# Token sums moved in time, a copy on ScalarE moved by one product, and rows gathered in three parts instead of four

### What is the reference?

```python
x = attention(q, k, v, g_q, g_k)              # rmsnorm of q and k, softmax; (1792, 768) tokens
logits = (x / |x|) @ (emb / |emb|).T / tau    # 8 experts
e = argmax(logits); gate = softmax(logits)[e]
for e in range(8):                            # one expert per token
    y[mask] = gate * (relu(x[mask] @ w1[e]) @ w2[e])      # 768 -> 1024 -> 768
out = (sigmoid(y @ w_gate) * (y @ w_val)) @ w_out         # 768 -> 1536 -> 768
```

### Which lines change?

- T4 of part 0 is formed in the experts' last job with the other three, into a buffer made of slot 3 of the two halves of `quads` and a new tile `spare`, instead of the pad of `Y`. VectorE's write of slot 3 in the first group waits for all 21 low splits.
- T1 and T3 of part 1 wait for two finished output tiles of chunk 0.
- ScalarE's copy of a group's first bank comes after the three high splits of the same step in chunk 0.
- A job's rows come in 3 gathers of 98 lines instead of 4 of 73: T is 294, index columns have 112 entries instead of 80, and the slot table has 168 columns instead of 224. VectorE scales gathers 0 and 2, ScalarE gather 1; TensorE turns 3 blocks per 128 columns of the model instead of 4.

The core of the diff; what is left out follows from the constants or adapts the operands' form:

```diff
...
 KD = DM // 128
-T = 292
+T = 294
+GATHERS = 3
 TS = 256
...
 ROW = DM + 1
-LINES = T // 4
-ROWS = 80
+LINES = T // GATHERS
+ROWS = 112
 EARLY = (B - 1) * NT
-CHUNKS = 28
+CHUNKS = 7 * GATHERS
 SLOTS = E * CHUNKS
...
 
-    for a in range(4):
+    for a in range(GATHERS):
         nc.gpsimd.indirect_dma_start(out=c.xr[:, a, :], out_offset=None, in_=x_rows[:, :],
...
 
+def blocks(x):
+
+    return [x[:, k, :, :] for k in range(3)]
+
+
 def sums_of_tokens(c, part):
...
     pad = c.Y[:, :, N:N + HT // 2].rearrange("p (k h) t -> p k h t", h=2)
-    T1, T4 = (high, pad) if part == 0 else (pad, high)
-    return T1, low, quarter(c.Y, part, 1, 0), T4
+    if part:
+        return blocks(pad), blocks(low), blocks(quarter(c.Y, part, 1, 0)), blocks(high)
+    spare = [by_halves(x)[:, 0, :, :] for x in (c.tmp[:, 0, 3:4, :], c.tmp[:, 1, 3:4, :], c.spare[:, :, :])]
+    return blocks(high), blocks(low), blocks(quarter(c.Y, part, 1, 0)), spare
 
...
 
-    B11, B12, B21, B22 = (quarter(c.Y, part, t, k) for k in range(2) for t in range(2))
+    B11, B12, B21, B22 = (blocks(quarter(c.Y, part, t, k)) for k in range(2) for t in range(2))
     T1, T2, T3, T4 = sums_of_tokens(c, part)
...
             pool.wait_ge(c.t_sum, token_sum_count(part, of, k))
-        nc.gpsimd.tensor_tensor(out[:, k, :, :], a[:, k, :, :], b[:, k, :, :], ALU.subtract).then_inc(c.t_sum, 1)
+        nc.gpsimd.tensor_tensor(out[k], a[k], b[k], ALU.subtract).then_inc(c.t_sum, 1)
 
...
             pool.sem_inc(x_asked, 1)
-            for which in (1, 3, 2):
+            for which in T_ORDER:
                 token_sums(nc, c, pool, 0, which)
...
             def scale(j):
-                for a in (0, 2):
-                    act.wait_ge(c.x_got[a], 16 * (j + 1))
-                    nc.scalar.activation(xr[0:R, a, 0:DM], xr[0:R, a, 0:DM], ACT.Copy,
-                                         scale=xr[0:R, a, DM:ROW]).then_inc(gated_act, 1)
+                act.wait_ge(c.x_got[1], 16 * (j + 1))
+                nc.scalar.activation(xr[0:R, 1, 0:DM], xr[0:R, 1, 0:DM], ACT.Copy,
+                                     scale=xr[0:R, 1, DM:ROW]).then_inc(gated_act, 1)
 
...
             def scale(j):
-                for a in (1, 3):
+                for a in (0, 2):
                     scale_rows(j, a)
 
-            scale_rows(0, 1)
+            scale_rows(0, 0)
             for f in range(2):
                 w1_split(0, f)
-            scale_rows(0, 3)
+            scale_rows(0, 2)
             for kd in range(KD):
...
                 if kd == 0:
-                    pe.wait_ge(gated_act, 2 * (j + 1))
+                    pe.wait_ge(gated_act, j + 1)
                     pe.wait_ge(gated_dve, 2 * (j + 1))
...
                 bank = tx[kd % TX]
-                for r in range(4):
+                for r in range(GATHERS):
                     last = nc.tensor.transpose(bank[:, r * R:(r + 1) * R], xr[0:R, r, kd * 128:(kd + 1) * 128],
...
                             sigmoid(P, 3)
-                        if q == 0:
-                            keep(P, gate, n)
                         if chunk == 0 and gi == 0 and q < 4:
...
                                 b_split(0, B_ORDER[0][q + 3], k)
+                        if q == 0:
+                            keep(P, gate, n)
                         if q == 4:
...
                 dve.wait_ge(summed, 7 * group + 1)
+                if group == 0:
+                    dve.wait_ge(b_lo, 21)
                 slot = tmp[:, group % 2, :, :]
...
 
-            token_sums(nc, c, pool, 0, 4)
             for chunk in range(6):
...
                     pool.wait_ge(b_lo, 21)
+                    pool.wait_ge(o_done, 2)
                     token_sums(nc, c, pool, 1, 1)
...
             c.tmp = sb("quads", [128, 2, 4, HT])
+            c.spare = sb("spare", [128, 1, HT])
             experts(nc, c, w1, w2, w_l2, w_sums, x_rows, table_of_slots, ids)
...
```

More of the change, by code:

```diff
@@ L759, in finish @@
                 dve.wait_ge(r.mapped, 1)
-                nc.vector.tensor_copy(c.index[:, :], sc[0][0:ROWS, 1, 0:4]).then_inc(c.first_index, 1)
+                nc.vector.tensor_copy(c.index[:, :], sc[0][0:ROWS, 1, 0:GATHERS]).then_inc(c.first_index, 1)
                 nc.vector.tensor_copy(c.indices[:, :], sc[0][0:ROWS, 1, 0:SLOTS]).then_inc(c.all_indices, 1)
@@ L1185, in experts @@
 def experts(nc, c, w1, w2, w_l2, w_sums, x_rows, table_of_slots, ids):
-    R = T // 4
+    R = LINES
     F1, F2 = FE // 128, KD
@@ L1243, in column_of @@
         def column_of(eng, j):
-            return eng.value_load(c.table[0:1, bass.ds(j + 3 * (J + 1), 1)], min_val=0, max_val=SLOTS - 4)
+            return eng.value_load(c.table[0:1, bass.ds(j + 3 * (J + 1), 1)], min_val=0, max_val=SLOTS - GATHERS)
         def jobs(eng, wait):
@@ L1336, in store_ids @@
                 nc.gpsimd.dma_start(ids[bass.ds(s, T), :].rearrange("(a l) o -> a (l o)", l=LINES),
-                                    table_of_slots[bass.ds(slot, 4), :]).then_inc(ids_out, 16)
+                                    table_of_slots[bass.ds(slot, GATHERS), :]).then_inc(ids_out, 16)
             for ring in range(2):
@@ L1351, in _ @@
                 pool.wait_ge(h_done, SPLIT + F1 * j + 1)
-                nc.gpsimd.tensor_copy(c.index[:, :], c.indices[:, bass.ds(column_of(pool, j + 1), 4)]).then_inc(index_in, 1)
+                nc.gpsimd.tensor_copy(c.index[:, :], c.indices[:, bass.ds(column_of(pool, j + 1), GATHERS)]).then_inc(index_in, 1)
                 pool.wait_ge(index_in, j + 1)
@@ L1445, in job_table @@
                                                     in1=c.base[:, :], op0=ALU.mult, op1=ALU.add))
-                only(nc.vector.scalar_tensor_tensor(out=c.vals[:, 3, :], in0=c.jstart[:, :], scalar=-4.0,
+                only(nc.vector.scalar_tensor_tensor(out=c.vals[:, 3, :], in0=c.jstart[:, :], scalar=-float(GATHERS),
                                                     in1=c.vals[:, 3, :], op0=ALU.mult, op1=ALU.add))
@@ L1455, in job_table @@
                 chain(nc.vector.tensor_reduce(c.tablef[:, 0:4, :], c.owned[:, :, :, :], AX.X, ALU.add))
-                only(nc.vector.scalar_tensor_tensor(out=c.tablef[:, 3, :], in0=c.jnum[:, :, 0], scalar=4.0,
+                only(nc.vector.scalar_tensor_tensor(out=c.tablef[:, 3, :], in0=c.jnum[:, :, 0], scalar=float(GATHERS),
                                                     in1=c.tablef[:, 3, :], op0=ALU.mult, op1=ALU.add))
@@ L1567, in _ @@
             pe.wait_ge(tokens_out, 1)
-            for a in range(4):
-                pe.wait_ge((gated_act, gated_dve)[a % 2], a // 2 + 1)
+            for a in range(GATHERS):
+                pe.wait_ge((gated_dve, gated_act)[a % 2], a // 2 + 1)
                 for kd in range(KD):
@@ L1572, in _ @@
                                                c.ident[0:R, 0:R])
-                    if a == 3:
+                    if a == GATHERS - 1:
                         last.then_inc(x_turned, 1)
@@ L1629, in B_source @@
             if i in (0, 1, 5):
-                return quarter(c.Y, part, *{0: (0, 0), 1: (0, 1), 5: (1, 1)}[i])
+                return blocks(quarter(c.Y, part, *{0: (0, 0), 1: (0, 1), 5: (1, 1)}[i]))
             return sums_of_tokens(c, part)[{4: 0, 2: 1, 3: 2, 6: 3}[i]]
@@ L1736, in b_split @@
                     act.wait_ge(c.t_sum, token_sum_count(part, {4: 1, 2: 2, 3: 3, 6: 4}[i], k))
-                nc.scalar.activation(BH[:, i, k, :].rearrange("p (h t) -> p h t", h=2), B_source(part, i)[:, k, :, :], ACT.Copy).then_inc(b_hi, 1)
+                nc.scalar.activation(BH[:, i, k, :].rearrange("p (h t) -> p h t", h=2), B_source(part, i)[k], ACT.Copy).then_inc(b_hi, 1)
             for i in B_ORDER[0][0:3]:
@@ L1844, in b_split @@
                 dve.wait_ge(b_hi, done_b[0])
-                nc.vector.tensor_tensor(BL[:, i, k, :].rearrange("p (h t) -> p h t", h=2), B_source(part, i)[:, k, :, :],
+                nc.vector.tensor_tensor(BL[:, i, k, :].rearrange("p (h t) -> p h t", h=2), B_source(part, i)[k],
                                         BH[:, i, k, :].bitcast(F32).rearrange("p (h t) -> p h t", h=2),
@@ L2041, in build @@
             c.W1L = far("W1L", [128, 2, KD, 128], F32R)
-            c.xr = far("xr", [ROWS, 4, ROW])
+            c.xr = far("xr", [ROWS, GATHERS, ROW])
             c.raw0 = far("raw0", [128, 2, DM])
             c.Sb = far("Sb", [128, 4, 384])
-            c.index = far("index", [ROWS, 4], U32)
+            c.index = far("index", [ROWS, GATHERS], U32)
             c.indices = far("indices", [ROWS, SLOTS], U32)
@@ L2069, in build @@
             c.w1_lo = sem_("w1_lo")
-            c.x_got = [sem_(f"x_got{a}") for a in range(4)]
+            c.x_got = [sem_(f"x_got{a}") for a in range(GATHERS)]
             c.x_written = [sem_(f"x_written{i}") for i in range(2)]
```

### Where does the old version spend its time?

The page is one execution under the profiler, slowest core; times in us unless marked ns, Lnnn a source line. Parts: engine busy times, 40 slices in busy tenths (PEclk is TensorE's granted clock), DMA queues, the critical chain, the costliest instruction groups (busy, mean ns, idle before and its releaser), DMA issues. The chain is left out here.

```text
span 1157.4 us, 22063 instructions
## 1 busy us (share of the span) xinstructions
PE 1107.3 (96%) x7366; PEld 977.7 (84%) x7367; DVE 785.6 (68%) x1416; ACT 605.3 (52%) x1423; POOL 379.6 (33%) x372
## 2 busy tenths in 40 slices
PE   7999999999959899999999898999999999999997
PEld 6566666766649899999999798999999999999997
DVE  5788878898676555565466896475569675574672
ACT  4777777777626555566566652242345343341441
POOL 7698888888431110111013403000003012010002
PEclk8999999999969999999999898999999999999999
DMA  4255564543427666887687342142241334331312
GB/s 124 87 152 150 167 200 140 149 118 104 130 67 195 164 188 175 214 213 188 162 212 199 94 131 75 43 129 76 78 115 55 101 105 151 109 103 48 110 42 96
DMA packets 207981, 149.20 MB, mean 129 GB/s; under 512 B 12648, under 2 KB 203752, under 8 KB 207920
## 3 DMA queue, kind: packets, MB, share of 16 engines
q1 hardware_dynamic: 203968, 133.80, 42.2%
q0 software_dynamic: 3712, 14.38, 4.3%
q10 hardware_dynamic: 240, 0.23, 0.1%
HBM read 127.85 MB, written 20.53 MB: 128 GB/s over the span
## 5 line engine op out<-in xcount | busy, mean ns | idle before, releaser
L1975 PE MATMUL qb<-BH,l_WH 128*128 128x448 f32 x504 | 186.8, 371 | 3.1 <-DVE BL L1845 3.0
L1977 PE MATMUL qb<-BH,l_WL 128*128 128x448 f32 x504 | 186.3, 370 | 0.0
L1976 PE MATMUL qb<-BL,l_WH 128*128 128x448 f32 x504 | 186.3, 370 | 0.0
L1682 ACT ACTIVATE l_WH<-stream 128x384 fp32r<-128x384 f32 x209 | 100.6, 515 | 131.0 <-PE ob L1998 106.1
L1916 POOL TENSOR_TENSOR quads<-quads 128x448 f32<-128x448 f32 x24 | 30.7, 1278 | 388.4 <-DVE quads L1786 388.4
L1786 DVE TENSOR_TENSOR quads<-qb,quads 128x448 f32<-128x448 f32 x168 | 100.2, 620 | 66.9 <-PE qb L1977 66.8
L1782 DVE TENSOR_TENSOR l_WL<-stream,l_WH 128x384 fp32r<-128x384 f32 x209 | 122.7, 605 | 20.4 <-ACT l_WH L1682 20.4
L790 ACT ACTIVATE PR<-sc,negmax 112x448 f32<-112x448 f32 x192 | 121.8, 657 | 1.2 <-DVE negmax L532 1.1
L1996 PE MATMUL ob<-l_WH,GH 128*128 128x384 f32 x336 | 114.0, 339 | 4.1 <-DVE GL L1837 3.5
L1532 PE MATMUL hb<-XH,W1H 128*128 128x256 f32 (+1 forms) x384 | 111.7, 291 | 4.4 <-issue 4.0
L1997 PE MATMUL ob<-l_WL,GH 128*128 128x384 f32 x336 | 113.4, 337 | 0.0
(11 more groups left out here) (249 smaller groups left out, 2564.6 us busy)
## 6 DMA issues: line engine op xcount, KB each, us to landing
raw<-in_moe_w_dram SPq DMA_DIRECT2D x68, 384.0 KB, 5.4
stream<-in_moe_w_dram SPq DMA_DIRECT2D x48, 512.0 KB, 4.7
stream<-w_sums SPq DMA_DIRECT2D x92, 192.0 KB, 2.5
w_sums<-Sb SPq DMA_DIRECT2D x12, 768.0 KB, 6.4
stream<-in_moe_w_out_dram SPq DMA_DIRECT2D x48, 192.0 KB, 2.4
stream<-in_moe_w_val_dram SPq DMA_DIRECT2D x36, 192.0 KB, 2.7
stream<-in_moe_w_gate_dram SPq DMA_DIRECT2D x33, 192.0 KB, 2.6
raw<-in_q_dram SPq DMA_DIRECT2D x24, 224.0 KB, 3.3
```

The costliest lines, as they stand in the source:

```text
L1975: nc.tensor.matmul(bank, wh, bh, start=(k == 0), stop=False)
L1976: nc.tensor.matmul(bank, wh, bl, start=False, stop=False)
L1977: mm = nc.tensor.matmul(bank, wl, bh, start=False, stop=(k == 2))
```

### How long did it take before?

| what | value |
|---|---|
| median time | 1168.18 us |
| the profiled execution, its span | 1158.91 us, 1157.4 us |
| TensorE, VectorE, ScalarE, GpSimd busy in the span | 1107.3, 785.6, 605.3, 379.6 us |
| granted clock of TensorE, mean of the span | 0.98 |
| entry to layer 2, 651 to 655 and 655 to 659 us: granted clock | 0.79, 0.50 |
| end of chunk 0, 710 to 714 and 714 to 718 us: granted clock | 1.00, 0.59 |
| same two stretches, TensorE busy | 2.37, 2.14 us of 4 each |
| ScalarE's wait before its first bank copy (to 658.89 us), ended by VectorE's low splits | 3.60 us |
| expert matmul on 256 columns, on 292 columns, mean | 290, 306 ns |
| slot table matmuls in routing, 112x224, x32 | 8.0 us busy |

### Faster or slower?

Change in run time: -1.1%.

| | before | after |
|---|---|---|
| median | 1168.69 us (4 runs, 1168.06 to 1170.84) | 1156.99 us (4 runs, 1155.25 to 1158.97) |
| ratio, 95% interval | | 0.9891, 0.9870 to 0.9912 |
| profiled execution, its span | 1158.91, 1157.4 us | 1155.25, 1153.8 us |

The interval means 10.3 to 15.2 us less. The two profiled executions are only 3.6 us apart: that of before is 9.3 us shorter than the kernel's first median, that of after 1.7 us shorter than its own. So the two profiles show only 3.6 of the 11.7 us. The first gap stood in the table before the change.

A forecast was written before the change was run, and what follows sets the result against it. The prediction took TensorE to bound the kernel almost everywhere (1107 of 1157 us busy), so its idle and half-clock time counts. Terms 6 + 1.3 made about 7 us less: 1161.2 us, range 1158.2 to 1165.5, faster 0.90.

The forecast's parts named there:

- The end of chunk 0: Holding part 1's token sums until two output tiles are done removes TensorE's 3.49 us wait and most slow clock: 6 us.
- copies of the output tiles: After the end of chunk 0, the moved sums slow these copies, but they have four banks of room; no size given.
- The entry to layer 2: Fourth sum formed in the last job leaves the first low splits alone; about 1.3 us gained.
- first product 0.5 us sooner: At layer 2's start, TensorE's first product, which waited 2.59 us, comes 0.5 us earlier with the splits left alone.
- second gap: At layer 2's start, the gap behind TensorE's first product closes; with the earlier product, about 1.3 us.
- the half clock stays: At layer 2's start, barrier and ScalarE's first copies stay, so a gap near 2 us and half clock after it stay.
- slower case: Fourth sum stretches VectorE's last splits past the barrier and moved sums starve output banks: near 1171 us, chance 0.04.
- The gathers: In the experts' jobs, three gathers for four are about even; smaller slot table may save 0.5 us in routing.
- The turns: In each job, 18 turns of 98 columns replace 24 of 73; they look bound by columns, so about even.
- the two more columns of the long jobs: In the experts' long jobs, two more columns cost 0.5 us.

The follow-up runs named there:

- second trace of the kernel before: The kernel before, run again with no edit to get another trace: 1169.37 us, a single execution.

### Why the prediction had the direction right and the size too small

**The main cause, measured.** The kernel went from 1168.69 to 1156.99 us (ratio 0.9891, 0.9870 to 0.9912) by two gains of about equal size. The moves of the token sums alone gave 0.9948, the three gathers alone 0.9946. The gain of the sums is mostly the single wait that holds T1 and T3 of part 1 until two output tiles are done: alone it gave 0.9956, and it removed TensorE's 3.49 us wait at the end of chunk 0 and the half clock behind it. The gain of the gathers has three parts by the traces: the experts start 1.2 us earlier and take 2.3 us less, with fewer waits for weights, and layer 2 takes 1.9 us less, where GpSimd's token sums run faster with T 294. That fewer gather instructions shorten the experts is shown by a run that issued three of the four in each job, with the work on the blocks as before (the fourth kept old rows): 0.9951, and 5.7 us less in the experts.

**The end of chunk 0: 6 us forecast, 6.4 us less in layer 2 by the trace, 5.1 us by the ratio (3.2 to 7.3).** The forecast said that the six token sums slow VectorE's low part of G, that TensorE's 3.49 us wait goes when they are held back, and that most of the half clock behind it goes too. With that wait for the output tiles as the only edit, layer 2 fell from 507.3 to 500.9 us, the low part of G from 1.57 to 0.62 us, and the clock stayed at 1.00 where it had been 0.59. The forecast also expected the moved sums to slow the copies of the output tiles; that did not happen: VectorE's copies kept their 0.56 us beside sums of 6.2 to 6.7 us in all, and TensorE waited for no bank there. In the kernel before, VectorE's adds that read a bank kept 0.61 us beside the sums, while its instructions with both inputs in SBUF took 0.8 to 1.6 us instead of 0.6. One pair shows how (start and duration in us):

```profile
707.82 1.54 POOL L1178 TENSOR_TENSOR Y<-Y 128x448 f32<-128x448 f32 x1
...
708.27 1.58 DVE L1837 TENSOR_TENSOR GL<-quads,GH 128x448 fp32r<-128x448 f32 x1
```

VectorE's low split began while the sum ran and ended 0.5 us after it, near its 0.62 us alone. The Trainium skill, "SBUF — State Buffer", section "Who interferes with whom", says that a VectorE instruction with two SBUF inputs contends with a GpSimd instruction that reads SBUF, and calls the port pair that they share an exclusive lock; the trace agrees, with these numbers.

**The entry to layer 2: 1.3 us forecast, 2.2 us measured; right in sign, wrong in how.** From TensorE's last expert product to GpSimd's product behind the third group of chunk 0, the traces have 52.0 us before and 49.8 after (51.7 with the three gathers alone, so 0.3 us of it is theirs). The step "first product 0.5 us sooner" failed: it waits 2.99 us, up from 2.59. The fourth sum did not become free in the last job. It stretched a pair of VectorE's low splits of W2 (an expert's second weights) from 1.87 to 2.66 us, and SyncE issues the first loads of layer 2 behind them, so the barrier came 1.4 us behind TensorE's last product, not 0.5. The gain is in the clock that follows: with six undisturbed low splits (3.30 us for 5.58) TensorE had no second gap, which the forecast had right, and the third 4 us of the entry ran at a granted clock of 1.00, up from 0.74, where the forecast had said that the half clock stays. With four gathers the same move ended GpSimd's drain after everyone else's, TensorE waited 4.70 us, and layer 2 was 1.5 us longer than without the move (502.4 against 500.9). So the danger named in the forecast's slower case, a barrier made late by the fourth sum, was real, though with the change it cost less than 1 us.

**The gathers: "about even" forecast, about 6 us measured. This is the step that failed.** The forecast put three gathers for four at nothing, as three turned blocks of 98 columns should cost TensorE what four of 73 do. The turns were judged rightly: both take 0.42 us per 128 columns of the model. Two things were left out. The first is the wait for weights. In the traces with four gathers and experts of 315 to 316 us, TensorE's products wait 4.9 to 7.1 us for low parts of W1, and in the second trace of the kernel before ScalarE's splits ahead of them wait 6.8 us for loads to land. With three gathers per job the products wait 3.1 us, and the experts take 313.4 us for 315.7. The profile that the forecast rested on has none of these waits and experts of 306.0 us: it is the one exception among the traces. Its 1158.91 us stood beside a median of 1168.18, and the forecast summed from its rows without asking where the other 9 us were. They were in the experts: 315.65 less 305.97 is 9.7 us. A typical execution would have shown the waits; that one gather fewer shortens them took a run to find. The second is layer 2, for which the forecast had no term from T 294: with the gathers as the only edit it took 505.4 us for 507.3, the six sums at the end of chunk 0 8.35 us for 8.84, and TensorE's wait behind them 3.00 us for 3.49.

**What stays open.** In the experts it is the number of gathers that matters and not their rows: cut to 16 rows each they left the time at 0.9997, widened from 80 to 112 rows at 1.0009. How a gather delays weight loads on another queue was not shown. Nor was why three gathers of 98 rows leave the experts at 313.4 us where dropping the fourth of four gathers leaves 309.9 us; 0.5 us of the waits for W1 and an estimated 1.6 us of clock (0.83 for 0.91 from 380 to 400 us) are part of it, and the two more columns of the long jobs, for which the forecast had 0.5 us. That T 294 makes the sums faster was seen but not isolated, and so was the earlier start of the experts (343.2 and 343.7 us with three full gathers, 344.2 to 346.9 in the other traces; in the run that dropped one gather the first job kept its four). These parts of the gathers' gain are read from one trace each; the ratio of the whole is 0.9925 to 0.9968. The move of ScalarE's first copy was not run alone.

### What carries over to other kernels?

Before summing from a profile, set its own time beside the median: where they differ by more than the change is worth, the profile is of an unusual execution, and waits of the usual one may be missing from it. Where two edits measure the same, compare them stage by stage before calling them the same gain. Hold side work of GpSimd back until the chain of VectorE that TensorE waits for is through; one semaphore wait gave 0.4% here, most of it a vanished idle time and the half clock behind it. Work moved ahead of a barrier is not free: it can stretch the instructions that others wait for before the barrier, or outlast them itself.

### What did the runs show of the hardware that was not expected?

- One kernel has executions whose experts take 306.0 and 315.65 us, with equal instructions and 507.3 us of layer 2 in both; TensorE's weight loads wait 0 and 7.9 us for W1L in them.
- A gather of 16 rows disturbs as much as one of 80: four of either leave 1169 to 1170 us, three of 80 leave 1164.29 us. GpSimd's own time for one also hardly depends on the rows: 0.84, 0.90 and 0.93 us for 16, 80 and 112 (the third gather of a job).
- GpSimd's drain at a barrier ended 3.8 us after its last token sum (661.71 to 665.5 us; 3.0 us after it in the change, 653.24 to 656.2), so work that ends just before a barrier delays it.
- The six sums of part 1 take 6.2 us where T is 294 (rows of `Y` of 2086 columns) and 6.7 us where it is 292 (2084 columns), in the same place behind the output tiles. In the old place, beside VectorE's splits, they take 8.35 and 8.84 us. The cause was not isolated.
